# Weight pieces of the first dense layer: order, placement and the engine that prepares them

### What does this kernel compute?

```python
scores = q @ k.T / sqrt(64)                    # 4 batches x 8 heads, 576 x 576 each
scores = where(scores >= rowmax - tau, scores, -1e9)
x = softmax(scores) @ v                        # heads side by side: 2304 tokens x 512
h = x @ moe_w_in                               # 512 -> 2048
x = (h * tanh(log1p(exp(min(h, 20))))) @ moe_w_out   # 2048 -> 512 (h where h > 20)
out = ((x @ moe2_w_a) * (x @ moe2_w_b)) @ moe2_w_out # 512 -> 1536 -> 512
```

### What was edited?

The pieces of the first layer are loaded and prepared in the order in which the steps use them (ORDER1: up steps 0 to 3, then down and up alternately), and a piece's place in W1 follows that order, from the end of W1 down. pT of the last pair's parity moves to the low end of the shared memory. The high parts of pieces 0 to 3 and of x are made by ScalarE inside the last pair, those of pieces 4 to 15 between the last evictions. GpSimd makes three low parts before its last normalisation; VectorE makes all other low parts of W1, of which one in each of the 16 blocks of the first chunk. In TensorE's queue the last transposes, the products with v and the first up steps are interleaved in another way. The second layer's pieces stay with GpSimd.

```diff
-            pT = [sb1(f"pT{i}", [P, KB, SEQ]) for i in range(2)]
-            prob, ptail = [None, None], [None, None]
+            pT, prob, ptail = [None, None], [None, None], [None, None]
             for i in (1, 0):
+                pT[i] = sb1(f"pT{i}", [P, KB, SEQ])
...
-        AHEAD1, AHEAD2 = 5, 12
+        ORDER1 = [0, 2, 4, 6] + [n for f in range(4, NF1) for n in (2 * (f - 4) + 1, 2 * f)] + [2 * f + 1 for f in range(NF1 - 4, NF1)]
+        PLACE1 = [ORDER1.index(n) for n in range(NW1)]
+        BY_POOL, AHEAD1, AHEAD2 = 3, 16, 12
...
-            return W1[:, NW1 - 1 - q, part, :] if q < NW1 else ...
+            return W1[:, NW1 - 1 - PLACE1[q], part, :] if q < NW1 else ...
...  (SyncE)
-            for p in (PAIRS - 2, PAIRS - 1):
-                sp.wait_ge(s_V, PIECES * (p - 1))
-                load_v(p)
-            sp.wait_ge(s_lo, 4 * PAIRS - 2)
+            sp.wait_ge(s_V, PIECES * (PAIRS - 3))
+            load_v(PAIRS - 2)
             for q in range(NW1 + NW2):
+                if q == 4:
+                    sp.wait_ge(s_V, PIECES * (PAIRS - 2))
+                    load_v(PAIRS - 1)
...
-                src = w1[q, :, :] if q < NW1 else w2[q - NW1, :, :]
+                src = w1[ORDER1[q], :, :] if q < NW1 else w2[q - NW1, :, :]
...  (TensorE)
-                    pe.wait_ge(s_wlo, 2 * f + 1)
+                    pe.wait_ge(s_wlo, PLACE1[2 * f] + 1)
...
-                    pe.wait_ge(s_wlo, 2 * f + 2)
+                    pe.wait_ge(s_wlo, PLACE1[2 * f + 1] + 1)
...
             for j in range(PIECES):
                 values(p - 1, j)
-            for i in range(4):
-                transpose(p, i)
+                if j < 4:
+                    transpose(p, j)
             h_step(0, 0, True)
+            transpose(p, 4)
+            transpose(p, 5)
+            transpose(p, 6)
             h_step(0, 1, True)
-            for i in range(4, GROUPS):
-                transpose(p, i)
+            transpose(p, 7)
+            transpose(p, 8)
+            values(p, 0)
+            transpose(p, 9)
+            values(p, 1)
+            transpose(p, 10)
             h_step(0, 2, True)
-            for j in range(PIECES):
+            for j in range(2, PIECES):
                 values(p, j)
...  (ScalarE, in two_pairs)
+                if m == PAIRS - 2:
+                    x_hi_of(0)
                 evacuate(m - 1, 7)
...
+                if m == PAIRS - 2:
+                    weight_hi(0)
+                    weight_hi(1)
                 evacuate(m, 0)
...
                 exp_tile(m + 1, 5)
+                if m == PAIRS - 2:
+                    weight_hi(2)
+                    weight_hi(3)
...  (ScalarE, after the pairs)
-            x_hi_of(0)
-            for q in range(AHEAD1):
-                weight_hi(q)
-            x_out(p - 1)
+            weight_hi(4)
+            weight_hi(5)
+            weight_hi(6)
             for i in range(4):
                 evacuate(p, i)
+                weight_hi(7 + i)
+            x_out(p - 1)
             exp_h(0, 0, True)
-            for i in range(4, GROUPS):
+            for i in range(4, 7):
                 evacuate(p, i)
+                weight_hi(7 + i)
+            for i in range(7, GROUPS):
+                evacuate(p, i)
+            for q in range(14, AHEAD1):
+                weight_hi(q)
             x_out(p)
...  (ScalarE, in a block of the first chunk)
-                        for q in (AHEAD1 + 2 * f, AHEAD1 + 2 * f + 1):
-                            if q < NW1:
-                                weight_hi(q)
+                        weight_hi(AHEAD1 + f)
...  (VectorE, in a block of the first chunk)
                     g_lo_of(F, f)
+                    if first:
+                        weight_lo(AHEAD1 + f)
...  (VectorE, before the first chunk)
             x_lo_of(0, 0)
-            for q in range(AHEAD1):
+            dve.wait_ge(s_wlo, BY_POOL)
+            for q in range(BY_POOL, 11):
                 weight_lo(q)
             guard_u(0)
             n_of(0, 0)
             hn_of(0, 0)
+            for q in range(11, AHEAD1):
+                weight_lo(q)
...  (GpSimd)
+            for q in range(BY_POOL):
+                weight_lo(q)
             normalise(PAIRS - 1, 1)
-            pool.wait_ge(s_wlo, AHEAD1)
-            for q in range(AHEAD1, NW1 + NW2):
+            pool.wait_ge(s_wlo, NW1)
+            for q in range(NW1, NW1 + NW2):
```

### Where does the old version spend its time?

One profiled execution on the slowest core, in us unless ns is written; L12 is line 12 of the kernel. 1 busy time (PEld: TensorE's weight loads), 2 busy tenths in 40 slices (PEclk: granted clock), 3 DMA queues, 4 the chain that ended last, 5 costly groups with the idle time before them and its releaser, 6 DMA issues.

```text
span 1223.6 us, 18558 instructions
## 1 busy us (share of the span) xinstructions
PE 1144.9 (94%) x6648; PEld 1033.6 (84%) x6648; DVE 717.4 (59%) x1447; ACT 556.5 (45%) x1083; POOL 336.6 (28%) x370
## 2 busy tenths in 40 slices
PE   4799999999878899999999998999999999999998
PEld 3566666666667799999999998999999999999997
DVE  5788887888479987878878799232121121221211
ACT  3677777777645554445454455432112121121211
POOL 4778888887346300000000023640000000000000
PEclk9999999999989999999999999999999999999999
DMA  5323424320223200000000012320000000000000
GB/s 137 78 63 87 98 53 99 83 67 23 89 69 88 77 1 1 0 0 0 0 0 0 0 38 59 112 70 27 1 1 26 0 26 0 0 26 0 26 1 26
DMA packets 32043, 47.44 MB, mean 39 GB/s; under 512 B 5872, under 2 KB 15088, under 8 KB 31984
## 3 DMA queue, kind: packets, MB, share of 16 engines
q1 hardware_dynamic: 31504, 46.09, 14.8%
q10 hardware_dynamic: 480, 0.59, 0.2%
HBM read 41.94 MB, written 4.72 MB: 38 GB/s over the span
## 4 chain that ended last, share of the span: by engine, by line
PE 73%; DVE 15%; issue 6%; ACT 4%; DMA 1%; POOL 1%; SPq 1%; DVEq 0%; ACTq 0%; POOLq 0%
PE AB L331 4%; PE OB L399 4%; PE BB L333 4%; PE OB L398 4%; PE AB L333 4%; PE AB L332 4%; PE BB L332 4%; PE BB L331 4%; PE OB L397 4%; PE HB L332 4%; PE YB L331 4%; PE HB L331 4%; PE HB L333 4%; PE YB L333 4%; PE YB L332 4%
## 5 line engine op out<-in xcount | busy, mean ns | idle before, releaser
L906 POOL TENSOR_TENSOR W<-stage,W 128x512 fp32r<-128x512 f32 x63 | 92.5, 1485 | 405.8 <-ACT W L465 405.8
L849 DVE TENSOR_TENSOR bc<-AB,bc 128x384 f32<-128x384 f32 x72 | 40.1, 558 | 264.6 <-ACT bc L663 264.6
L663 ACT ACTIVATE bc<-BB 128x384 f32<-128x384 f32 x72 | 35.3, 490 | 262.7 <-PE BB L333 259.8
L331 PE MATMUL HB<-x_hi,W 128*128 128x384 f32 x384 | 131.9, 343 | 16.5 <-POOL W L906 16.5
L331 PE MATMUL YB<-g_hi,W 128*128 128x384 f32 x384 | 130.1, 339 | 6.1 <-DVE g_lo L775 6.0
L477 ACT ACTIVATE e_sb<-S,nmax 128x576 f32<-128x576 f32 x144 | 106.9, 742 | 57.0 <-DVE nmax L697 56.9
L697 DVE TENSOR_REDUCE nmax<-S 128x1 f32<-128x576 f32 x144 | 108.7, 755 | 39.1 <-PE S L229 23.6
L332 PE MATMUL HB<-x_lo,W 128*128 128x384 f32 x384 | 130.4, 340 | 0.0
L333 PE MATMUL HB<-x_hi,W 128*128 128x384 f32 x384 | 130.1, 339 | 0.0
L333 PE MATMUL YB<-g_hi,W 128*128 128x384 f32 x384 | 129.9, 338 | 0.0
L332 PE MATMUL YB<-g_lo,W 128*128 128x384 f32 x384 | 129.6, 337 | 0.0
(11 more groups left out here) (86 smaller groups left out, 2686.4 us busy)
## 6 DMA issues: line engine op xcount, KB each, us to landing
stage<-w SPq DMA_DIRECT2D x68, 256.0 KB, 2.7
qk_raw<-qkT SPq DMA_DIRECT2D x32, 288.0 KB, 4.3
v_sb<-v SPq DMA_DIRECT2D x16, 320.0 KB, 3.2
out<-xT SPq DMA_DIRECT2D x18, 256.0 KB, 2.6
qk_raw<-qkT SPq DMA_DIRECT2D x30, 144.0 KB, 3.8
qk_raw<-qkT SPq DMA_DIRECT2D x30, 128.0 KB, 4.2
qk_raw<-qkT SPq DMA_DIRECT2D x30, 16.0 KB, 3.9
qk_raw<-qkT ACTq DMA_DIRECT2D x2, 144.0 KB, 5.8
```

The lines of the kernel that those rows point to most:

```text
L331: pe.matmul(o, w_hi, m_hi, start=first, stop=False)
L906: pool.tensor_tensor(w_slot(q, 1), stage[stage_of[q]][:], w_slot(q, 0).bitcast(f32), ALU.subtract).then_inc(s_wlo, 1)
```

### How fast was the old version?

| | |
|---|---|
| median of 3 runs | 1225.48 us |
| the profiled execution's own time | 1225.6 us |
| its span | 1223.6 us |
| TensorE matmul busy | 1144.9 us, 94% |
| VectorE busy | 717.4 us, 59% |
| ScalarE busy | 556.5 us, 45% |
| GpSimd busy | 336.6 us, 28% |
| L906, GpSimd's low parts of W | 63 pieces, mean 1485 ns |

### What was expected?

It took TensorE to bound the kernel on both sides of the change. Waits for pieces, a 2.9 us gap and reduced clock gave 22 us gross; after costs given back, 15 us remained: 1210 us, range 1203 to 1218.

### Did it help?

New time over old: 0.9852, so faster.

The changed kernel took 1206.22 us (median of 4 runs, 1205.46 to 1209.21) against 1224.73 us for the kernel before (median of 4 runs), a ratio of 0.9852 with a 95% interval of 0.9832 to 0.9873: 18.5 us faster. The profiled execution took 1205.89 us, its span is 1203.7 us.

A forecast was written before the change was run, and what follows sets the result against it.

The forecast's parts named there:

- the first term: Between last attention pair and first chunk's end: matmuls into HB wait 16.5 us for weight pieces, which should nearly go.
- VectorE's operations "returning" to half a microsecond: First chunk: with GpSimd silent, VectorE's operations, 1.6 us beside it, should return to about half a microsecond.
- VectorE's new load: First chunk: a low part costs VectorE 0.74 us, load rises from 8.05 to about 9.9 of 10 us, costing 2 to 4 us.
- The waits left over: First YB step still waits some 3 us for its gate, the last about 2 us for a piece made late.
- the reduced clock: Between last attention pair and first chunk's end: about 3 us of reduced granted clock should go.
- its other side: ScalarE's copies stall on stage buffers ahead of evictions, GpSimd delays last normalisation, VectorE overruns: about 1230 us; slower 0.05.

### Why was the prediction right, and where its reasons were not?

**The main cause.** Most of the 18.5 us, 14.9 us where it was tried alone, comes from taking GpSimd's subtractions out of the first chunk of the dense layer. In the kernel before, GpSimd made two low parts of 128x512 per block there, and each stretched one of VectorE's operations with two inputs in SBUF from 0.55 to about 1.65 us; VectorE, not TensorE, then set the pitch of a block, 5.46 us against the 4.16 us that TensorE's matmuls need. Giving these low parts to VectorE in the kernel before, with no piece begun earlier, took it from 1225.1 to 1210.3 us. Letting GpSimd do two subtractions per block in the changed kernel, with the pieces still early, took it back to 1225.3 us. The Trainium skill, page "SBUF — State Buffer", section "Who interferes with whom", says that a VectorE instruction with two SBUF inputs contends with a GpSimd instruction that reads SBUF, and calls the port pair that they share an exclusive lock. The trace agrees: m_n, which reads m_u from SBUF twice, began 0.3 us after GpSimd's subtraction of about 1.55 us and ended 0.4 us after its end.

**The time and its direction** held: 1210 us was forecast, with a range of 1203 to 1218, and 1206.2 was measured.

**The step that was misread** is the first term: matmuls into HB (the up steps) wait 16.5 us for weight pieces, so early pieces should give nearly all of it back. One of these waits, 5.7 us, was a late piece: it stayed (6.3 us) where only the engine was changed, and the whole change put a wait of 2.9 us for the first gate, VectorE's product that a down step reads, in its place. The other eleven, 10.8 us in sum, were slack of a loop that VectorE paced: TensorE had to be idle 1.3 us per block somewhere, and the pieces were where it showed. With early pieces and GpSimd still subtracting twice per block, TensorE waited 17.4 us for VectorE's gate instead and nothing was won. That the term had the right size is in good part luck: the same change also took the work off GpSimd, and so removed the pace behind the waits. The prediction had this in half a sentence, as VectorE's operations "returning" to half a microsecond, and gave it no term. The rows that it names there do not show the half microsecond; the trace of the kernel before does, 0.55 us for m_g at 418.39 us, where GpSimd has one subtraction left.

**VectorE's new load** was priced at 2 to 4 us over the chunk and cost nothing that shows: a block with one low part takes VectorE 3.90 us when it is behind (384.48 - 380.58 in the trace of the changed kernel), less than TensorE's 4.16. The prediction had taken a block as 4 us, from 60 matmuls counted in 10 us; such a count includes those cut by the ends of the stretch, and at 0.173 us from start to start some 58 fit. A cost of 2 to 4 us that did not come is as large as the 3.8 us by which the forecast was too slow; that it is the reason is not shown.

**The waits left over** were sized well: 2.9 us for the first gate (3 forecast) and 1.8 us for the last piece (2 forecast). Of the reduced clock about 3 us were to go, and about that much went. The granted clock was 0.83, 1.00, 0.77 and 0.89 in the four stretches of 10 us from 320 us on, and is 1.00, 1.00, 0.85 and 0.98 in the changed kernel; what is missing from full clock falls from 5.1 to 1.7 us, 3.4 us less. This is an estimate from these figures, and an upper one, as a low clock costs nothing while TensorE is idle. What is left comes after the wait for the first gate: 2.9 us without a matmul, seven matmuls, then ten that last 0.52 us instead of 0.34, at the lower of TensorE's two levels (1.2 of 2.4 GHz).

**The tail** won 3.2 us and the last pair paid 1.6 us for the copies put into it, a price that the prediction left out. TensorE's new interleaving there is worth nothing measurable (1207.1 us with the old order put back). What matters is that the first copies are early: with them behind the last pair, and GpSimd's three low parts given to VectorE, ScalarE stalled on a stage load, TensorE idled 6.1 us, and the kernel took 1213.0 us. That is the mechanism that the prediction named for its other side, ScalarE's copies stalling ahead of evictions; the early start keeps it away here, though the two parts of that run were not tried apart.

**Left open.** How much the order of need alone is worth was not tried by itself. All of early start, order and places together are worth about 4 us once VectorE makes the low parts: 1210.3 us in the kernel before with that alone, 1206.2 us with the whole change, in different batches of runs (3.6 us when each is set against the kernel before in its own batch). With GpSimd subtracting twice per block they were worth nothing.

### What carries over to other kernels?

A wait of TensorE names the last thing that came, not what sets the pace: look which engine has no idle time in that stretch (VectorE was busy 9.79 of 10 us in the kernel before) and whether its operations last longer than elsewhere in the same trace. Work given to GpSimd to relieve VectorE was not free for VectorE here, where both read SBUF; compare the price of doing it on VectorE (0.69 us here) with what it takes from VectorE on GpSimd (1.1 us here). In-order copies that depend on a load should be started early enough that an eviction never stands behind them.

### What did the runs show of the hardware that was not expected?

A subtraction of 128x512 on GpSimd took 1.56 us beside these operations of VectorE (1.25 us each, 3.75 us for three, beside its masks, the thresholding of the scores) and 1.1 us of VectorE's time (1.65 - 0.55), more than the 0.69 us that VectorE needs to do it. The price came in whole operations: one stretched operation per block with one subtraction, two with two. It works the other way as well: GpSimd's four normalisations of 128x576 took 3.24 us beside these masks, which read one of their two inputs from PSUM, and 5.61 us while VectorE made low parts, as the timeline of the changed kernel has them:

```profile
297.99 3.24 POOL L928 TENSOR_SCALAR prob<-prob,rinv,fill 128x576 f32<-128x576 f32 x4
...
318.61 5.61 POOL L928 TENSOR_SCALAR prob<-prob,rinv,fill 128x576 f32<-128x576 f32 x4
```

The change did not reach every place where the price is paid. In the last chunk of the first layer GpSimd makes low parts of the second layer's weights, one per block, in both kernels. There, in the changed kernel, one operation per block is stretched again (1.65 us), the pitch is 4.39 us, and TensorE waits 3.1 us for VectorE's gate at that chunk's end:

```profile
702.94 1.65 DVE L820 SCALAR_TENSOR_TENSOR bc<-m_u 128x384 f32<-128x384 f32 x1
```

What giving these pieces to VectorE as well would bring was not tried.
